# First products of two feed-forward layers by one level of Strassen's algorithm

**Profiler page.** How to read it: one execution, slowest core, us unless ns; L and a number is a source line. 1 busy time by engine, 2 the same in 40 slices (tenths; PEclk the granted TensorE clock), 3 DMA queues, 4 the chain that set the end, 5 groups by cost and what they waited for, 6 DMA issues and landing times.

```text
span 1105.3 us, 17928 instructions
## 1 busy us (share of the span) xinstructions
PE 1069.6 (97%) x6516; PEld 980.1 (89%) x6516; DVE 456.7 (41%) x1283; ACT 423.4 (38%) x1030; POOL 171.4 (16%) x184
## 2 busy tenths in 40 slices
PE   5999999899999999999999999999999999999998
PEld 4777776679999999999999999999999999999997
DVE  6777778764432222312322333533223232332322
ACT  5777667663431232222222233533223232222322
POOL 8777777630000000000000000000000000000000
PEclk9999999999999999999999999999999999999999
DMA  7555555113200000000000022310000000000000
GB/s 242 149 149 153 154 149 146 49 37 89 67 1 1 1 0 0 0 0 0 0 0 0 29 77 83 89 30 29 1 1 29 0 28 0 0 28 0 28 0 28
DMA packets 48449, 51.66 MB, mean 47 GB/s; under 512 B 2990, under 2 KB 38830, under 8 KB 48394
## 3 DMA queue, kind: packets, MB, share of 16 engines
q1 hardware_dynamic: 48394, 50.94, 15.7%
HBM read 41.63 MB, written 4.87 MB: 42 GB/s over the span
## 4 chain that ended last, share of the span: by engine, by line
PE 90%; DVE 6%; issue 2%; ACT 1%; DMA 0%; DVEq 0%; SPq 0%; POOL 0%; ACTq 0%; POOLq 0%
PE HP L935 15%; PE HP L937 15%; PE HP L936 15%; PE YP L936 11%; PE YP L937 11%; PE YP L935 11%; PE OP L904 4%; PE TP L888 4%; PE SC L873 3%; DVE PR L651 2%; DVE X L689 2%; PE SC L874 1%; DVE PT L673 1%; DMA Qraw<-in_qT 0%; PE MP L911 0%
## 5 line engine op out<-in xcount | busy, mean ns | idle before, releaser
L935 PE MATMUL HP<-XS,WA 128*128 128x384 f32 x576 | 194.6, 338 | 0.0
L937 PE MATMUL HP<-XS,WA 128*128 128x384 f32 x576 | 193.0, 335 | 0.0
L936 PE MATMUL HP<-XS,WA 128*128 128x384 f32 x576 | 192.7, 335 | 0.0
L754 DVE TENSOR_TENSOR AC<-AC,HP 128x384 f32<-128x384 f32 (+2 forms) x78 | 40.3, 523 | 292.9 <-PE HP L937 292.9
L805 DVE TENSOR_TENSOR AC<-HP,AC 128x384 f32<-128x384 f32 (+1 forms) x108 | 54.3, 512 | 216.3 <-ACT AC L579 216.3
L579 ACT ACTIVATE AC<-HP 128x384 f32<-128x384 f32 x96 | 47.2, 492 | 215.8 <-PE HP L937 215.3
L935 PEld LDWEIGHTS HP<-XS,WA 128*128 128x128 f32 x576 | 108.2, 188 | 2.6 <-issue 0.2
L936 PEld LDWEIGHTS HP<-XS,WA 128*128 128x128 f32 x576 | 108.2, 188 | 2.4
L937 PEld LDWEIGHTS HP<-XS,WA 128*128 128x128 f32 x576 | 108.1, 188 | 0.0
L888 PE MATMUL TP<-ident,PR 128*128 128x128 f32 (+1 forms) x480 | 89.4, 285 | 17.5 <-issue 6.9
L517 ACT ACTIVATE AC<-HP 128x384 f32<-128x384 f32 x72 | 35.4, 492 | 177.2 <-PE HP L937 177.1
(11 more groups left out here) (105 smaller groups left out, 1998.9 us busy)
## 6 DMA issues: line engine op xcount, KB each, us to landing
X<-in_w SPq DMA_DIRECT2D x52, 256.0 KB, 3.0
Kraw<-in_kT SPq DMA_DIRECT2D x16, 576.0 KB, 4.0
Qraw<-in_qT SPq DMA_DIRECT2D x16, 576.0 KB, 6.2
out_rows<-OS SPq DMA_DIRECT2D x18, 256.0 KB, 2.2
QO<-QA SPq DMA_DIRECT2D x15, 288.0 KB, 6.9
Vt<-in_v SPq DMA_DIRECT2D x16, 256.0 KB, 3.0
WRAW<-in_w SPq DMA_DIRECT2D x16, 256.0 KB, 6.7
Vt<-in_v SPq DMA_DIRECT2D x16, 32.0 KB, 1.9
```

The costliest lines, as they stand in the source:

```text
L754: dve.tensor_tensor(AC[:, m % 2, cols], AC[:, m % 2, cols], HP[:, 1, cols], ALU.mult).then_inc(prod_done if part is None else prod_part, 1)
L935: pe.matmul(dst, w(0), x(0), start=start, stop=False)
L936: pe.matmul(dst, w(0), x(1), start=False, stop=False)
L937: return pe.matmul(dst, w(1), x(0), start=False, stop=stop)
```

**Starting point.**

- time, median of 3 runs: 1108.91 us (1106.61 to 1110.13)
- time of the profiled execution: 1107.05 us
- span of the profile: 1105.3 us, 17928 instructions
- PE busy: 1069.6 us (97%), 6516 matmuls
- weight loads (PEld) busy: 980.1 us (89%)
- DVE busy: 456.7 us (41%)
- ACT busy: 423.4 us (38%)
- POOL busy: 171.4 us (16%), all of it in attention
- chain that ended last: PE 90%, DVE 6%, issue 2%, ACT 1%
- HBM read, written: 41.63 MB, 4.87 MB

**Reference program.**

```python
def _moe_ref(x, w_gate, w_val, w_out, rms_g):       # x: 2304 x 512
    rms = np.sqrt(np.mean(x * x, axis=-1, keepdims=True) + 1e-06)
    xn = x / rms * rms_g
    g = xn @ w_gate                                  # 512 x 1536
    silu = g * (1.0 / (1.0 + np.exp(-g)))
    val = xn @ w_val                                 # 512 x 1536
    return (silu * val @ w_out).astype(np.float32)   # 1536 x 512

def _moe2_ref(x, w_in, w_out):
    h = x @ w_in                                     # 512 x 2048
    g = h - np.tanh(h)
    return (g @ w_out).astype(np.float32)            # 2048 x 512

def reference(**kwargs):
...
    attn_out = _attn_ref(**attn_kwargs)              # scores with a decay bias, causal softmax, times v
    x = np.ascontiguousarray(attn_out.transpose(0, 2, 1, 3)).reshape(B * S, H * D)
    x = _moe_ref(x=x, **moe_kwargs)
    return _moe2_ref(x=x, **moe2_kwargs)
```

**Patch.** The first product of each layer is computed for pairs of blocks: a superchunk of 768 tokens is two column blocks of 384, the 512 features are two row blocks of 256, and two tiles of 128 hidden rows (layer 1: gate and value of the same tile; layer 2: two neighbouring tiles) are the two row blocks of the result. One such unit is seven block products instead of eight, in the variant of Strassen's algorithm by Winograd. GpSimd forms the sums of the weights (ST) for each unit and the sums of the blocks of X for each superchunk; ScalarE and VectorE split both into parts (WU, XC); VectorE adds the products up (U, T, V). Weights are no longer kept: in every superchunk each unit's and each second weight tile is loaded and split again. The hidden rows of a whole superchunk are kept (HF, and X for the last four tiles of layer 2), and the second product follows after all units of the superchunk, with all eight PSUM banks. There are 3 superchunks and so 6 phases (3 per layer); layer 1 has 12 units in each, layer 2 has 8. The normalised X of the first superchunk, its sums and splits, and the first two weight units are made during attention, the norm of the later superchunks in the superchunk before. The loops over chunks are unrolled.

```diff
-NCH = TOK // CH
+SCW = 2 * CH
+NSC = TOK // SCW
...
+UNITS, DEPTH = (M1, M2 // 2), (M1, M2)
+UP, UP_ALL = (0, NSC * UNITS[0]), NSC * sum(UNITS)
+PHASES = [(mlp, sc) for mlp in range(2) for sc in range(NSC)]
...
+PRODUCTS = [(3, 0, 0, True), (0, 5, 1, True), (1, 3, 2, True), (2, 4, 3, True),
+            (4, 1, 0, False), (6, 2, 2, False), (5, 6, 3, False)]
+EARLY = 4
+MS_UNIT, RINV_UNIT, NORM_UNIT = 5, 6, M1 - 2
+XC_AT, WU_AT = 2, 9
...
+        XC = sb("XC", [P, 2, 7, 2, CH], F32R)
+        ST = sb("ST", [P, 2, 7, 2 * P], F32)
+        WU0 = sb("WU0", [P, 2, 7, 2 * P], F32R)
...
+        WU1 = sb("WU1", [P, 2, 7, 2 * P], F32R)
+        U, T, V = (sb(name, [P, 2, CH], F32) for name in "UTV")
+        HF = sb("HF", [P, 12, SCW], F32)
+        HS = sb("HS", [P, 2, 2, SCW], F32R)
+        WR = sb("WR", [P, 2, DM], F32)
+        WD = sb("WD", [P, 2, 2, DM], F32R)
+        SW = sb("SW", [P, 2, SCW], F32)
+        BK = pb("BK", [P, 8, BANK], F32)
+        WU = (WU0, WU1)
+        MS = BK[:, 7, P:P + CH]
+        MW = [BK[:, j, 0:CH] for j in (1, 5)]
+        ROWS = HF[:, 8:12].rearrange("p a f -> p (a f)").rearrange("p (r f) -> p r f", f=DM)
...
+            def load_unit(u):
+                mlp = int(u >= UP[1])
+                row = mlp * M1 + (u - UP[mlp]) % UNITS[mlp]
+                if u == 2:
+                    sp.wait_ge(wu0_lo, 2)
+                elif u > 2:
+                    sp.wait_ge(wu_lo, 2 * (u - 2))
+                sp.dma_start(ST[:, u % 2, 3:7], w_up[row]).then_inc(raw_in[u % 2], 16)
+            def load_deep(mlp, sc, k):
+                d = deep(mlp, sc, k)
+                if d >= 2:
+                    sp.wait_ge(d_lo, 2 * (d - 2) + 1)
+                else:
+                    sp.wait_ge(o_evac, ALL)
+                sp.dma_start(WR[:, d % 2], w_down[mlp * M1 + k]).then_inc(wr_in[d % 2], 16)
...
+            def sums(u):
+                raw = ST[:, u % 2]
+                pool.wait_ge(raw_in[u % 2], 16 * (u // 2 + 1))
+                pool.tensor_tensor(raw[:, 1], raw[:, 6], raw[:, 5], ALU.add).then_inc(s_done, 1)
+                pool.wait_ge(s_done, 4 * u + 1)
+                pool.tensor_tensor(raw[:, 0], raw[:, 1], raw[:, 3], ALU.subtract).then_inc(s_done, 1)
+                pool.tensor_tensor(raw[:, 2], raw[:, 3], raw[:, 6], ALU.subtract).then_inc(s_done, 1)
+                pool.wait_ge(s_done, 4 * u + 3)
+                pool.tensor_tensor(raw[:, 6], raw[:, 4], raw[:, 0], ALU.subtract).then_inc(s_done, 1)
...
+            def combine(x, j):
+                sc = x % NSC
+                b11, b12, b21, b22 = (block_of_x(sc, i, half) for i, half in ((0, 0), (0, 1), (1, 0), (1, 1)))
+                if x == 0:
+                    pool.wait_ge(xc0_lo, (1, 3, 4, 2)[j])
+                else:
+                    pool.wait_ge(xc_lo, 7 * (x - 1) + (1, 3, 4, 2)[j])
+                wait(pool, xc_add, 4 * x + j)
+                dst, a, b = ((b11, b12, b11), (b12, b22, b12), (b11, b22, b11), (b21, b21, b11))[j]
+                pool.tensor_tensor(dst, a, b, ALU.subtract).then_inc(xc_add, 1)
...
+            def gates(mlp, sc, i):
+                u = unit(mlp, sc, i)
+                j = u % 2
+                if mlp == 0:
+                    pool.wait_ge(act_done, acted(u) + 2)
+                    pool.wait_ge(comb, 5 * u + 3)
+                    h = hidden_half(i, sc, 1)
+                    pool.tensor_tensor(h, h, T[:, j], ALU.mult).then_inc(h_done, 1)
+                    pool.wait_ge(comb, 5 * u + 5)
+                    h = hidden_half(i, sc, 0)
+                    pool.tensor_tensor(h, h, U[:, j], ALU.mult).then_inc(h_done, 1)
+                else:
+                    for n, (m, half, c) in enumerate(((2 * i + 1, 1, T), (2 * i, 1, V), (2 * i + 1, 0, U))):
+                        pool.wait_ge(act_done, acted(u) + (1, 3, 4)[n])
+                        h = hidden_half(m, sc, half)
+                        pool.tensor_tensor(h, c[:, j], h, ALU.subtract).then_inc(h_done, 1)
+            for x, (mlp, sc) in enumerate(PHASES):
+                for i in range(UNITS[mlp]):
+                    u = unit(mlp, sc, i)
+                    if u + 2 < UP_ALL:
+                        sums(u + 2)
+                    gates(mlp, sc, i)
+                if x + 1 < len(PHASES):
+                    for j in range(4):
+                        combine(x + 1, j)
...
+            def weights_hi(u, part):
+                cols = slice(0, EARLY) if part == 0 else slice(EARLY, 7)
+                act.wait_ge(s_done, 4 * (u + 1))
+                if u >= 2:
+                    act.wait_ge(p_done, 7 * (u - 1))
+                else:
+                    act.wait_ge(k_lo, 2 * (B * PAIRS - 1))
+                    act.wait_ge(q_lo, 2 * (B * PAIRS - 1))
                     act.nop(nofuse=True)
...
+                act.activation(WU[u % 2][:, 0, cols], ST[:, u % 2, cols], ACT.Copy).then_inc(wu_hi, 1)
+            def p1(u):
+                act.wait_ge(p_done, 7 * u + 1)
+                if u >= 2:
+                    act.wait_ge(h_done, gated(u - 1))
+                act.activation(U[:, u % 2], BK[:, u % 2 * 4, 0:CH], ACT.Copy).then_inc(p1_out, 1)
+            def activate(mlp, sc, i, n):
+                u = unit(mlp, sc, i)
+                if mlp == 0:
+                    if n == 0:
+                        act.wait_ge(p_done, 7 * u + 5)
+                        if u == 0:
+                            act.wait_ge(o_evac, ALL)
+                        act.activation(hidden_half(i, sc, 0), BK[:, u % 2 * 4, 0:CH], ACT.Silu).then_inc(act_done, 1)
+                    else:
+                        act.wait_ge(comb, 5 * u + 4)
+                        act.activation(hidden_half(i, sc, 1), V[:, u % 2], ACT.Silu).then_inc(act_done, 1)
+                else:
+                    m, half = ((2 * i + 1, 1), (2 * i, 0), (2 * i, 1), (2 * i + 1, 0))[n]
+                    if i == 4 and n == 0 and sc:
+                        act.wait_ge(row_out, 16 * 6 * sc)
+                    if n == 1:
+                        act.wait_ge(p_done, 7 * u + 5)
+                        act.activation(hidden_half(m, sc, half), BK[:, u % 2 * 4, 0:CH], ACT.Tanh).then_inc(act_done, 1)
+                    else:
+                        act.wait_ge(comb, 5 * u + (3, 0, 4, 5)[n])
+                        act.activation(hidden_half(m, sc, half), (T, 0, V, U)[n][:, u % 2], ACT.Tanh
+                                       ).then_inc(act_done, 1)
...
+            def deep_hi(mlp, sc, k):
+                d = deep(mlp, sc, k)
+                act.wait_ge(wr_in[d % 2], 16 * (d // 2 + 1))
+                if k >= 2:
+                    act.wait_ge(d_mm, d - 1 - PHASES.index((mlp, sc)))
+                elif d >= 2:
+                    act.wait_ge(y_mm, outs(mlp, sc))
+                act.activation(WD[:, d % 2, 0], WR[:, d % 2], ACT.Copy).then_inc(d_hi, 1)
+                i = k if mlp == 0 else k // 2
+                act.wait_ge(h_done, gated(unit(mlp, sc, i) + 1))
+                if mlp:
+                    act.wait_ge(c11_done, unit(mlp, sc, i) + 1 - UP[1])
+                act.activation(HS[:, d % 2, 0], hidden(k, sc), ACT.Copy).then_inc(d_hi, 1)
+            def x_hi(x, j):
+                mlp, sc = PHASES[x]
+                act.wait_ge(p_done, 7 * unit(mlp, sc, 0))
+                wait(act, xc_add, 4 * x + (0, 0, 0, 1, 2, 3, 4)[j] if j > 2 else 0)
+                if mlp == 0:
+                    act.wait_ge(xnw_done, KT * (sc - 1) + (2 if j == 0 else 4))
+                act.nop(nofuse=True)
+                act.activation(XC[:, 0, j], xc_source(sc, j), ACT.Copy).then_inc(xc_hi, 1)
...
+            for x, (mlp, sc) in enumerate(PHASES):
+                end = UNITS[mlp] - 1
+                for i in range(UNITS[mlp]):
+                    u = unit(mlp, sc, i)
+                    if i < end:
+                        weights_hi(u + 1, 0)
+                    else:
+                        deep_hi(mlp, sc, 0)
+                    p1(u)
+                    if mlp:
+                        activate(mlp, sc, i, 0)
+                    if i < end:
+                        weights_hi(u + 1, 1)
+                    else:
+                        deep_hi(mlp, sc, 1)
+                    if mlp == 0 and sc + 1 < NSC and i == MS_UNIT:
+                        root_wide(sc + 1)
+                    for n in range(*((1, 4) if mlp else (0, 2))):
+                        activate(mlp, sc, i, n)
+                    if mlp == 0 and sc + 1 < NSC and i < KT:
+                        square_wide(sc + 1, i)
+                for k in range(DEPTH[mlp]):
+                    if k + 2 < DEPTH[mlp]:
+                        deep_hi(mlp, sc, k + 2)
+                    if x + 1 < len(PHASES):
+                        if XC_AT <= k < XC_AT + 7:
+                            x_hi(x + 1, k - XC_AT)
+                        if WU_AT <= k < WU_AT + 1:
+                            for part in range(2):
```

(224 more changed lines are left out.)

539 lines of the change are left out of this document (151 added, 388 removed).

**Predicted.** TensorE was taken to bound both feed-forward layers. 1108.9 - 62 (fewer matmuls) + 25 (layer 2 waits) + 5 (root, reciprocals, phases, attention) = 1077 us; predicted 1076 us, range 1055 to 1100 us.

**Outcome.** New time over old: 0.9881, so faster.

The kernel after takes 1094.89 us (median of 4 runs, 1094.13 to 1097.61) against 1108.79 us (1106.61 to 1110.13) for the kernel before. The ratio is 0.9881, with a 95% interval from 0.9858 to 0.9904: faster by 1.2%, about 14 us, where 33 us were forecast.

What follows compares the result with a forecast made beforehand.

Steps and rivals of the forecast that it cites:

- What the change saves on TensorE: In both feed-forward layers: 2520 matmuls of 384 columns instead of 2880, 360 x 0.1735 us, taking 62 us off.
- the ring: In layer 2, ScalarE and VectorE queues hand work back and forth: 8.5 us against a 7.3 us unit, giving back 25 us.
- another 5 us or so: Added cost of the next superchunk's root and reciprocals, changes of phase, and work moved into attention: 5 us or so.
- The way to the other side: GpSimd or more waiting slows layer 1 units too: 60 at 8.6 us, end near 1128 us; chance of slower 0.10.

**Why the forecast had the right sign and more than twice the gain.**

**What the change saves on TensorE** was forecast as 62 us: 360 matmuls fewer at 0.1735 us. This held. Where TensorE isn't held up, the third superchunk of layer 1, a unit (the seven block products of two tiles of hidden rows, 42 matmuls) takes 88.23 / 12 = 7.35 us. Layer 1 became 34.1 us shorter, of 37.5 us for its 216 matmuls: some 7.5 us go to stalls described below, and about 4 us net of savings had not been counted. Among them is the old kernel's last tile of each of six chunks, whose second product was cut in pieces by tokens: with the tile before it 36 matmuls in 5.1 us, where 24 whole ones take 4.2 (the 72 matmuls that are gone beyond the 360).

**The main cause of the small gain is layer 2's first products.** ScalarE and VectorE, each working through a fixed order, hand the unit back and forth in a ring that is longer than TensorE's 7.35 us. That was forecast, at 8.5 us a unit and 25 us in all; it measured 9.33 us a unit, and the three stretches of first products take 74.0 + 71.7 + 70.7 = 216.4 us where 24 unhindered units are 176.4: 40 us are given back (some 1.6 of them by a fall of the clock for 3.4 us in the first stretch, an estimate from the 72.4 us that this stretch took in a run without the fall), and layer 2 became 12.1 us slower than before although it has 144 matmuls fewer. That the order of the queues is the cause, not the amount of work, is shown by one move: with the first tanh of a unit put behind the second weight split, and nothing else changed, the three stretches fell to 184.8 us and the kernel from 1094.9 to 1065.1 us. That is 1.3 us a unit; 0.2 us of it is the second low split, which GpSimd held up less in the new order.

**The step that failed is the size of the ring.** The forecast put it at 8.50 us, with the low splits at durations from a kernel in which nothing runs beside them, and put the effect of GpSimd on them at nothing; GpSimd's work was named only as a risk for layer 1, without a price in the sum. Its terms as forecast, and start to start in one unit of the trace (a high split is ScalarE's copy to fp32r, the low split VectorE's subtraction behind it, the gate h - tanh(h)):

| step | forecast us | measured us |
|---|---|---|
| last tanh | 0.49 | 0.43 |
| high split, 1024 elements | 1.15 | 1.07 |
| low split, 1024 | 1.20 | 1.50 |
| three additions | 1.67 | 1.85 |
| first tanh | 0.49 | 0.43 |
| high split, 768 | 0.89 | 0.87 |
| low split, 768 | 0.94 | 1.55 |
| gate | 0.56 | 0.47 |
| two additions | 1.11 | 1.16 |
| sum | 8.50 | 9.33 |

The two low splits make up 0.91 us, more than the whole difference. Their prices were scaled from a kernel in which GpSimd does nothing after attention. Here it works beside VectorE: where no GpSimd instruction overlaps, the splits take 1.23 and 0.95 us, as forecast; where one does, 1.49 and 1.32 us, and up to 2.04. Additions with an input in PSUM take 0.55 us either way. In that unit both splits begin while GpSimd is at a gate, which has 0.49 and 0.82 us left, and take 0.34 and 0.68 us longer than undisturbed ones. With GpSimd's weight sums cut to 2 columns (so that the products are not the reference's) the second of these gates started earlier and had 0.33 us left, the units fell from 9.33 to 8.85 us and the kernel to 1085.3 us; a kernel without the gates beside the splits was not run. The Trainium skill, in "SBUF — State Buffer", section "Who interferes with whom", says that a VectorE instruction with two SBUF inputs contends with a GpSimd instruction that reads SBUF, and that one with at most one SBUF input, outside the modes that use two ports, doesn't; its section "Summary: rules for kernel authors" says that the second to issue is blocked until the first is done. The trace agrees with the first two: 1.23 against 1.49 us for the split, 0.55 us with and without GpSimd for the additions. With the blocking it agrees roughly: the delays of 0.34 and 0.68 us are somewhat below what the gates had left.

**The forecast's "another 5 us or so"** for attention, root and reciprocals and changes of phase was too low: these came to 18.8 us, 11.3 in attention and 7.5 of stalls in layer 1. Attention is 11.3 us longer up to the first product of layer 1. In the third batch ScalarE waits 5.66 us in front of the squares of the second chunk, for GpSimd to finish the norm of the first; it can't go on to the exponentials behind them. Each root in the middle of attention takes two table loads of 1.28 us, and there is one root more than before. Behind TensorE's waits of 1.5, 2.4 and 1.5 us the granted clock falls to 0.5 of full speed, which is 1.2 GHz, for 3.4, 6.8 and 3.4 us; the profiled execution of the kernel before has one such fall of 3.4 us there. With these squares at later steps the kernel took 1088.0 us, 6.9 us less, and in its profiled execution the clock fell once, for 3.4 us. These falls differ between executions: by the mean granted clock of all runs (0.989 to 0.992 in the kernel after, 0.995 to 0.998 in this one) the other three of this one must have had more or longer ones than the profiled one. The fall of 6.8 us, which goes with the wait of 5.66 us, is in all four profiled executions that have the wait and not in this one. Which share of the 6.9 us is the wait and which the clock isn't separated; the 4 us that are left of the delay were not tested. In layer 1 another 3.7 us are lost in each of the first two superchunks, those in which the norm of the next is computed, and none in the third; 0.7 of the 3.7 us are the four matmuls of the mean square, which the kernel before has too. What the rest is spent on was not tested.

**The sum.** The forecast was short by 15 us in layer 2 and 14 us in attention and layer 1, against about 8 us of savings that had not been counted (4 in layer 1, 3 in layer 2, and 1.5 us at the end): forecast 1076 us, measured 1094.9 us (the profiled spans, from which these terms are taken, differ by 12.2 us, the medians by 14). That the time still lies between 1055 and 1100 us owes something to luck, since these savings offset more than a quarter of the two shortfalls. The way to the other side that was named, units of layer 1 caught in such a ring too, didn't come: they are 7.3 to 7.8 us (behind the first, which holds attention's last products), save the one with the mean square and the last one in each of the first two superchunks (8.5 to 8.7 us). In layer 1's order no activation stands before the second split.

**What to carry to other kernels.**

When work is moved from the busiest engine to the others, add up a turn of their fixed orders, not their busy shares: here no engine but TensorE was busy for more than three quarters of layer 2's first products, and still 40 us were lost, some 30 of which came back by moving one instruction behind another. An instruction that waits should stand behind those that could already run. Price the moved operations as they run beside the new neighbours: here VectorE's subtraction of 1024 elements with both inputs in SBUF took 1.49 us beside GpSimd in place of 1.23, and its addition with one input in PSUM 0.55 us either way. And read the clock and the length of attention from more than one execution: with the same attention, layer 1 began anywhere from 246.9 to 249.3 us.

**What was not expected of the hardware.**

- A GpSimd sum of 2 columns, first behind the gates and mostly beside a split of VectorE, takes 0.88 us in the mean, against 0.20 to 0.25 us for the ones behind it; with the first and the last tanh of a unit both moved behind splits, a gate that takes 1.02 us alone took 2.00 us when it began during a split. The two engines make each other wait, by turns.
- The clock falls in attention though TensorE's mean busy share there is 85%: after waits of 1.5 to 2.4 us the granted clock was 0.5 for 3.4 to 6.8 us at a time, in all 13.6 us of attention in the profiled execution of the kernel after and 3.4 us in that of the one before. In other executions of the same attention it was 17.1 and 20.5 us.
